# The second layer's down product as seven half-block products, three of them kept for the end of each tile

**Profiler page.** The page is one execution under the profiler, slowest core; times in us unless marked ns, Lnnn a source line. Parts: engine busy times, 40 slices in busy tenths (PEclk is TensorE's granted clock), DMA queues, the critical chain, the costliest instruction groups (busy, mean ns, idle before and its releaser), DMA issues.

```text
span 842.3 us, 14883 instructions
## 1 busy us (share of the span) xinstructions
PE 836.0 (99%) x5462; PEld 773.7 (92%) x5462; DVE 572.9 (68%) x1382; ACT 339.4 (40%) x841; POOL 133.6 (16%) x254
## 2 busy tenths in 40 slices
PE   8999999999999999999999999999999999999998
PEld 7999999999999999999999988888898898898887
DVE  7776676667667366667779676779665678665664
ACT  7666565565565354444445321224211123211111
POOL 6000000000000100522222222222222222222200
PEclk9999999999999999999999999999999999999999
DMA  6754368866454722989877865555845455654502
GB/s 233 268 158 144 112 210 300 287 222 222 157 170 151 233 93 75 298 252 284 254 213 229 250 201 146 142 144 138 248 117 123 115 119 145 161 125 100 127 12 75
DMA packets 81464, 148.58 MB, mean 176 GB/s; under 512 B 8432, under 2 KB 25584, under 8 KB 81392
## 3 DMA queue, kind: packets, MB, share of 16 engines
q1 hardware_dynamic: 49136, 88.89, 31.3%
q0 software_dynamic: 32256, 58.73, 27.8%
HBM read 107.23 MB, written 40.37 MB: 175 GB/s over the span
## 4 chain that ended last, share of the span: by engine, by line
PE 98%; DMA 1%; DVE 0%; SPq 0%; issue 0%; DVEq 0%; ACT 0%
PE hid L700 27%; PE hid L648 16%; PE acc L678 16%; PE acc L750 16%; PE acc L725 5%; PE bank_x L750 4%; PE bank_y L750 4%; PE bank_x L780 2%; PE bank_x L771 2%; PE bank_y L729 1%; PE bank_x L729 1%; DMA plain_mem<-in_v 1%; PE bank_x L835 1%; PE bank_y L835 1%; PE bank_x L700 0%; PE bank_y L700 0%
## 5 line engine op out<-in xcount | busy, mean ns | idle before, releaser
L700 PE MATMUL hid<-split_mem 128*128 128x384 f32 x1302 | 257.1, 335 | 0.0
L700 PEld LDWEIGHTS hid<-split_mem 128*128 128x128 f32 x1302 | 227.9, 188 | 15.5 <-issue 1.1
L623 POOL DMA_DIRECT2D split_mem<-factors_scratch x224 | 118.9, 535 | 657.2 <-PE hid L700 339.6
L1401 DVE TENSOR_TENSOR plain_mem<-hid,plain_mem 128x384 f32<-128x384 f32 x217 | 118.2, 554 | 109.4 <-PE hid L700 109.3
L1020 ACT ACTIVATE split_mem<-plain_mem 128x384 fp32r<-128x384 f32 x128 | 67.3, 526 | 279.9 <-DVE plain_mem L1412 278.9
L750 PE MATMUL acc<-w_out,split_mem 128*128 128x512 f32 x576 | 148.3, 393 | 0.0
L648 PE MATMUL hid<-split_mem 128*128 128x384 f32 (+2 forms) x780 | 147.2, 337 | 0.0
L678 PE MATMUL acc<-split_mem,w_out 128*128 128x384 f32 x768 | 145.1, 337 | 0.0
L648 PEld LDWEIGHTS hid<-split_mem 128*128 128x128 f32 x780 | 133.3, 188 | 2.5 <-issue 2.4
L678 PEld LDWEIGHTS acc<-split_mem,w_out 128*128 128x128 f32 x768 | 133.1, 188 | 1.2 <-issue 0.2
L750 PEld LDWEIGHTS acc<-w_out,split_mem 128*128 128x128 f32 x576 | 106.7, 188 | 16.9
(11 more groups left out here) (131 smaller groups left out, 839.3 us busy)
## 6 DMA issues: line engine op xcount, KB each, us to landing
split_mem<-factors_scratch POOLq DMA_DIRECT2D x224, 256.0 KB, 3.1
factors_scratch<-plain_mem SPq DMA_DIRECT2D x88, 256.0 KB, 3.1
plain_mem<-in_qk SPq DMA_DIRECT2D x15, 640.0 KB, 5.6
plain_mem<-in_v SPq DMA_DIRECT2D x18, 512.0 KB, 4.2
plain_mem<-in_w_in_a SPq DMA_DIRECT2D x24, 256.0 KB, 3.1
factors_scratch<-split_mem SPq DMA_DIRECT2D x24, 256.0 KB, 3.5
plain_mem<-x_scratch SPq DMA_DIRECT2D x8, 768.0 KB, 6.2
out<-plain_mem SPq DMA_DIRECT2D x17, 256.0 KB, 2.8
```

The lines of the kernel that those rows point to most:

```text
L623: pool.dma_start(ring[k % 2][:, n].rearrange("p w c -> p (w c)"), factors[(PER if w else 0) + c, PRODUCTS[n]]).then_inc(factor_cast[k % 2] ...
L700: mm = pe.matmul(product_bank(k, n)[:, 0:TILE], ring[k % 2][:, n, wi, cc * 128:(cc + 1) * 128], xc[n][:, xi, cc * TILE:(cc + 1) * TILE], s ...
L1401: dve.tensor_tensor(to, product_bank(k, made_by)[:, 0:TILE], of, ALU.add).then_inc(summed, 1)
```

**Timings so far.**

| what | value |
|---|---|
| median of 3 runs | 844.59 us (844.17 to 845.6) |
| the profiled execution's own time | not recorded apart from the timed runs |
| its span | 842.3 us |
| PE busy | 836.0 us (99%) |
| DVE busy | 572.9 us (68%) |
| ACT busy | 339.4 us (40%) |
| POOL busy | 133.6 us (16%) |
| DMA moved | 148.58 MB, mean 176 GB/s |
| chain of work that ended last | PE 98%, DMA 1% |
| granted TensorE clock | full in every slice of the span |

**Task.**

```python
def _moe_ref(x, w_in, w_out, s, b):          # layer one, 2304 tokens, 512 -> 2048 -> 512
    h = x @ w_in
    r = np.maximum(h, 0.0)
    g = s * (r * r) + b
    return (g @ w_out).astype(np.float32)

def _moe2_ref(x, w_in, w_out, alpha):        # layer two, the same sizes
    h = x @ w_in
    g = np.maximum(h, 0.0) + alpha * np.minimum(h, 0.0)
    return (g @ w_out).astype(np.float32)

x = attention(q, k, v)   # 4 x 8 heads, 576 positions, window of 64
x = _moe_ref(x, ...)
return _moe2_ref(x, ...)
```

**Change tried.** The down product of layer two is also made of seven half-block products per step, each of 9 matmuls of 256 columns (63 in a step for 36 of 512). Four of them (`live`) run in turn with the up product of the next step. The operands of the three others are kept in SBUF (`late`, in the place of the split `w_out`), and their 24 products run at the end of the tile (`deferred`, eight for each of three sums; the last eight beside the first step of the next tile). Their factors, sums and differences of blocks of `w_out`, are made by GpSimd during layer one (`make_down`), stored in DRAM (`down_factors`, 7 x 8 blocks of 256 KB) and fetched for every product into a ring of 14. GpSimd also makes the four sums of quarters of each step (`pair_sums`) and the factor sums of the next tile, both off DVE. The loads of the up product's factors move from GpSimd's queue to SyncE's. At the tile's end the partial sums are put together by DVE (`join`) and GpSimd (`join_sums`) and stored. Of DVE's work in a step, `sum_up` x7, `leak` x4 (with two buffers `under` in place of one) and four low steps stay; eight times three more low steps come at the tile's end.

```diff
+    LIVE, LATE, RING = 4, 3, 14
+    TURNS = 7 * PER
+    NV = NW - 1
+    HALF = DM // 2
...
+    def turn(k, i):
+
+        v, c = divmod(k - PER, PER)
+        return TURNS * v + LIVE * c + i
+
+    def late_turn(v, d, c):
+
+        return TURNS * v + LIVE * PER + PER * d + c
...
+            def load_factor(k, n):
+
...
+                sp.dma_start(ring[k % 2][:, n].rearrange("p w c -> p (w c)").bitcast(F32),
+                             factors[(PER if w else 0) + c, PRODUCTS[n]]).then_inc(factor_cast[k % 2][n], 16)
...
+            def load_down(q):
+
+                v, at = divmod(q, TURNS)
+                if at < LIVE * PER:
+                    c, i = divmod(at, LIVE)
+                else:
+                    i, c = divmod(at - LIVE * PER, PER)
+                    i += LIVE
+                if q >= RING:
+                    sp.wait_ge(f_used, q - RING + 1)
+                if v == 0:
+                    sp.wait_ge(full_kept, 64 * (c + 1))
+                    sp.wait_ge(high_kept, 96 * (c + 1))
+                sp.dma_start(w_ring[q % RING].bitcast(F32), down_factors[c, i]).then_inc(w_here[q % RING], 16)
...
-            def cast_factor(k, n):
...
-                    pool.wait_ge(product, 7 * (k - 2) + n + 1)
-                pool.dma_start(ring[k % 2][:, n].rearrange("p w c -> p (w c)"),
...
+            def down_round(at, of, done):
+                pool.wait_ge(down_step, done)
+                pool.tensor_copy(at.bitcast(F32R), of).then_inc(down_step, 1)
+
+            def down_rest(at, of, high, done):
+                pool.wait_ge(down_step, done)
+                pool.tensor_tensor(at, of, high, ALU.subtract).then_inc(down_step, 1)
...
+            def pair_sums(k):
+
+                p, (v, c) = k - PER, divmod(k - PER, PER)
+                a11, a21, a22 = quarters
+                if k == PER:
+                    pool.wait_ge(made_lo, NI)
+                    for b in range(4):
+                        pool.wait_ge(made_stored[b], 16 * made_so_far(NI, b))
+                pool.wait_ge(h_active, 4 * k + 2)
+                if p:
+                    pool.wait_ge(f_ready, live_ready(k - 1, 2))
+                pool.tensor_tensor(s3, a11, a21, ALU.subtract).then_inc(s_sums, 1)
+                pool.wait_ge(h_active, 4 * k + 3)
+                if p:
+                    pool.wait_ge(f_ready, live_ready(k - 1, 3))
+                    pool.wait_ge(s_sums, 4 * p - 1)
+                pool.tensor_tensor(s1, a21, a22, ALU.add).then_inc(s_sums, 1)
+                pool.wait_ge(s_sums, 4 * p + 2)
+                late_free(pool, v, c, 0)
+                pool.tensor_tensor(late[c][0], s1, a11, ALU.subtract).then_inc(s_sums, 1)
+                pool.wait_ge(s_sums, 4 * p + 3)
+                pool.wait_ge(h_active, 4 * k + 4)
+                late_free(pool, v, c, 2)
+                pool.tensor_tensor(late[c][2], late[c][1], late[c][0], ALU.subtract).then_inc(s_sums, 1)
...
+            def join_sums(v):
+
+                pool.wait_ge(joined, 6 * v + 2)
+                pool.wait_ge(bank_kept, 6 * v + 6)
+                pool.tensor_tensor(kept_sum[2], joint, kept_sum[2], ALU.add).then_inc(pool_joined, 1)
+                pool.wait_ge(pool_joined, 4 * v + 1)
+                pool.tensor_tensor(joint, joint, kept_sum[3], ALU.add).then_inc(pool_joined, 1)
+                pool.wait_ge(pool_joined, 4 * v + 2)
+                pool.tensor_tensor(kept_sum[3], kept_sum[2], kept_sum[3], ALU.add).then_inc(pool_joined, 1)
+                pool.tensor_tensor(kept_sum[1], kept_sum[2], kept_sum[1], ALU.subtract).then_inc(pool_joined, 1)
...
-            def gather(k, n):
-
-                w, c = divmod(k, PER)
-                a = ROWS[n]
-                if n == 0:
-                    pe.wait_ge(q_ready, 4 * k + 3)
-                if n == NO:
-                    pe.wait_ge(q_ready, 4 * k + 4)
-                if n == 0 and w == 1:
-                    pe.wait_ge(*split_count(NP + 2 * c + 1))
+            def live(k, i):
+
+                v, c = divmod(k - PER, PER)
+                q = turn(k, i)
+                pe.wait_ge(f_ready, q + 1)
+                pe.wait_ge(w_here[q % RING], 16 * (q // RING + 1))
                 if c == 0:
-                    pe.wait_ge(rows_act, NOB * (w - 1) + rows_order(w - 1).index(a) + 1)
-                for j in range(2):
+                    if v == 0:
+                        pe.wait_ge(rows_act, NOB)
+                    else:
+                        pe.wait_ge(joined, 6 * v)
+                for u in range(3):
+                    bank, opens = unit_at(i, u)
                     for m, (gi, wi) in enumerate(((0, 0), (0, 1), (1, 0))):
-                        mm = pe.matmul(rows_bank[a][:, :], gq[k % 2][j][:, gi, a * 128:(a + 1) * 128],
-                                       w_out[:, wi, 2 * c + j, :], start=(c == 0 and j == 0 and m == 0),
-                                       stop=(c == PER - 1 and j == 1 and m == 2))
-                if c == PER - 1:
-                    mm.then_inc(rows_done, 1)
-                elif n == NOB - 1:
-                    mm.then_inc(pair_down, 1)
+                        mm = pe.matmul(bank, parts[q % 8][:, gi, u * 128:(u + 1) * 128], down_w(q, wi),
+                                       start=(c == 0 and opens and m == 0), stop=(c == PER - 1 and m == 2),
+                                       skip_group_check=True)
+                mm.then_inc(f_used, 1)
+
+            def deferred(v, d, c):
+
+                q = late_turn(v, d, c)
+                pe.wait_ge(f_ready, q + 1)
+                pe.wait_ge(w_here[q % RING], 16 * (q // RING + 1))
+                if c == 0:
+                    if d == 0:
+                        pe.wait_ge(summed, 7 * PER * (v + 2))
+                    else:
+                        pe.wait_ge(bank_kept, 6 * v + 2 * d)
+                for u in range(3):
+                    bank = late_bank(d)[u // 2][:, HALF * (u % 2):HALF * (u % 2 + 1)]
+                    for m, (gi, wi) in enumerate(((0, 0), (0, 1), (1, 0))):
+                        mm = pe.matmul(bank, parts[q % 8][:, gi, u * 128:(u + 1) * 128], down_w(q, wi),
+                                       start=(c == 0 and u != 1 and m == 0), stop=(c == PER - 1 and m == 2),
+                                       skip_group_check=True)
+                    if u == 1 and c == PER - 1:
+                        mm.then_inc(late_done, 1)
+                mm.then_inc(f_used, 1)
...
-            for n in range(NOB):
-                gather(NK - 1, n)
+            for k in range(PER + 1, NK):
+                w, c = divmod(k, PER)
+                if c == 0:
+                    for n in range(PER):
+                        deferred(w - 2, 2, n)
+                        if n < 7:
+                            multiply(k, n)
+                else:
+                    multiply(k, 0)
+                    live(k - 1, 0)
+                    multiply(k, 1)
+                    live(k - 1, 1)
+                    multiply(k, 2)
+                    multiply(k, 3)
+                    live(k - 1, 2)
+                    multiply(k, 4)
+                    multiply(k, 5)
+                    live(k - 1, 3)
+                    multiply(k, 6)
+                if c == PER - 1:
+                    for i in range(LIVE):
+                        live(k, i)
+                    for d in range(2):
+                        for n in range(PER):
+                            deferred(w - 1, d, n)
+            for n in range(PER):
+                deferred(NV - 1, 2, n)
...
+            def high(q, of):
+                if q >= 8:
+                    act.wait_ge(f_used, q - 7)
+                elif q >= 4:
+                    act.wait_ge(rows_done, NOB)
+                else:
+                    act.wait_ge(pair_down, PER - 1)
+                act.activation(parts[q % 8][:, 0], of, ACT.Copy).then_inc(f_hi, 1)
...
+            def low(q, of):
+                dve.wait_ge(f_hi, q + 1)
+                dve.tensor_tensor(parts[q % 8][:, 1], of, parts[q % 8][:, 0].bitcast(F32), ALU.subtract).then_inc(f_ready, 1)
+
+            def live_low(k, i):
+                low(turn(k, i), summed_live(i))
+
+            def late_low(v, d, c):
+                low(late_turn(v, d, c), late[c][d])
...
-                place, below = hidden(k, n), scratch[:, 2]
+                place, below = hidden(k, n), under[n % 2]
                 dve.wait_ge(summed, 7 * k + (1, 4, 5, 7)[n])
-                if k >= 1 or n >= 1:
-                    dve.wait_ge(h_active, 4 * k + n)
+                dve.wait_ge(h_active, 4 * k + n - 1)
                 dve.tensor_scalar(below, place, 0.0, alpha[:, f:f + 1], ALU.min, ALU.mult).then_inc(h_below, 1)
                 dve.wait_ge(h_below, 4 * (k - PER) + n + 1)
...
+                tile = w - 1
                 sum_up(k, 0)
+                if k == PER:
+                    factor_low(1, 4)
+                if c == 0 and tile:
```

(153 more changed lines are left out.)

407 lines of the change are left out of this document (282 added, 125 removed).

**Estimate beforehand.** TensorE was taken to bound the kernel where the change acts: 844.6 - 19 (matmuls) + 7 (waits in steps) + 4 (tile ends), about 836 us, range 822 to 853; faster by over 0.2% had chance 0.68.

**Outcome.** Run time went up by 6.2%.

The kernel after takes 897.23 us (median of 4, 893.8 to 898.02), the kernel before 844.39 us: a ratio of 1.0618, interval 1.0598 to 1.0639. It is 53 us slower, where 8 us faster was forecast. The profiled execution took 897.54 us with a span of 895.7 us.

A forecast was written before the change was run, and what follows sets the result against it.

The forecast's parts named there:

- The price of a matmul of 256 columns: TensorE's down products in layer two: 0.120 us per matmul, at most 0.129; 63 of them take 7.56 us a step.
- The saving of 19 us in TensorE's work: Layer two's steps: 36 matmuls (8.34 us) replaced by 63 (7.56 us), saving 0.78 us a step, 19 us in all.
- the doubled factor loads in layer two: Factor transfers: expected to stay hidden, with no time added.
- VectorE's work per step: Layer two's steps: fixed work of 10.0 us stays, while a step with only four down products shortens from 15.7 to 11.7 us.
- the bank of the sixth up product: VectorE's 2.1 us in series against TensorE's 2.1 us of other work: some 0.35 us wait in most of 21 steps, 7 us.
- the worst case: Matmuls at 0.129 us, VectorE slowed by GpSimd holding TensorE 0.7 us per live step: about 858 us; any slower result 0.27.
- the three tile ends: Last quarters pass sum, leaky step and split with little TensorE work to hide them: 1 to 1.5 us each, 4 us.
- should stay hidden: GpSimd's work during layer one: expected hidden, with no time added.

**Why the prediction was wrong.**

The forecast was 836 us, 8 us faster; the change made the kernel 53 us slower (897.2 for 844.4 us).

**Main cause.** The change gives GpSimd four sums per step and others at the tile ends, all reading SBUF, and VectorE's operations that read two operands from SBUF (and the `tensor_scalar` of the leaky step) last longer while such a sum runs (1.0 to 1.2 us in the steps, 1.9 to 2.2 at the tile ends). At the same time a step became too short for that: VectorE's own operations of a step come to 10.0 us by their durations; they had 15.7 us before, and 11.6 us after, with the hold-ups on top. So TensorE waited for VectorE in nearly every step and at every tile end. Cutting GpSimd's sums in the steps to a few columns gave 24 us and shortened the step from 13.13 to 12.27 us; cutting its joining sums gave 12 us (25 and 10 us of it in layer two's own share of the profiles). The same kind of sum added to the kernel before, its result unused, cost that kernel 33 us, and fills of the same total length cost nothing. The remaining 0.7 us of a step are the order and length of VectorE's list. Moving half of the leaky step from VectorE to ScalarE, with one sum earlier, gave 34 us with all work kept, and the step fell from 13.13 to 11.57 us, TensorE's own pace.

**What was right.** The price of a matmul of 256 columns: 0.120 us forecast, 0.119 measured. The up product kept its 0.175. The saving of 19 us in TensorE's work is real: with one of VectorE's sums earlier, half of the leaky step on ScalarE and the tile ends reordered, TensorE was busy 352.1 us in layer two for 369.4 before, and layer two took 364.6 us for 372.5, the rest of the saving being eaten by waits at the tile ends. That the doubled factor loads in layer two stay hidden held too: with them cut to an eighth the steps kept their 13.1 us.

**The step that failed.** The prediction took VectorE's work per step at the durations of the kernel before ("10.0 us ... stays") and looked at one place, the bank of the sixth up product, where it gave TensorE a wait of 0.35 us in each of 21 steps, 7 us in all. At that place TensorE lost 0.24 us. The wait that counts stood at the next bank, that of the seventh up product: its sum comes on VectorE behind a leaky step and a split that first waits 0.59 us for ScalarE, and both had grown beside GpSimd's sums, from 0.41 and 0.55 to 0.92 us each. TensorE waited 1.07 us there, and a step took 13.13 - 11.6 = 1.5 us too long, 32 us over 21 steps. Of the 1.5 us, 0.86 went away with GpSimd's sums. On average the leaky step's first half went from 419 to 644 ns and the splits (the low steps of VectorE) from 554 to 727. A slowed VectorE stood in the prediction only as the worst case, at 0.7 us a step, half of what was measured; with matmuls of 0.129 us it gave 858 us, 39 us too low.

In the steps of layer two before, GpSimd did no sums, so the rows that the prediction used could not show the hold-up. The start of the same trace has one case, though. DVE, then POOL, in the kernel before:

```profile
20.23 1.11 DVE L1227 TENSOR_TENSOR w_out<-plain_mem,w_out 128x512 fp32r<-128x512 f32 x1 [0.29 <-ACT w_out L931]
```

```profile
20.88 2.04 POOL L602 TENSOR_TENSOR split_mem<-plain_mem,split_mem 128x128 fp32r<-128x128 f32 x4
```

VectorE's subtraction took 1.11 us there, beside GpSimd's; the median of the 32 like it is 0.69 us.

The Trainium skill (SBUF — State Buffer, section "Who interferes with whom") states that a VectorE instruction with two SBUF inputs contends with a GpSimd instruction that reads SBUF, not with one that only writes it, and that one with at most one SBUF input does not, outside the two-port modes. The runs agree: with sums of 0.86 us added to the kernel before, splits went from 554 to 935 ns and VectorE's sums that read one operand from PSUM stayed at 552; with fills of the same total length added, splits stayed at 553. The leaky step's `tensor_scalar` has one tensor input in SBUF and went from 419 to 626 ns beside the sums. The same section of the Trainium skill counts `tensor_scalar` among the operations that can enter a two-port mode, and says that such a mode contends with GpSimd. Beside the fills it rose to 432 ns only (the longest 711, for 423 before); in which mode it ran no run shows.

**Second term: the tile ends.** The prediction gave the three tile ends 1 to 1.5 us each, 4 us, for the last quarters on their way through sum, leaky step and split. Measured at each inner end: 1.8 us for the last step's split, 0.4 and 2.5 us for deferred splits held up by GpSimd's joining sums, 4.4 us for the last joins, which stood at the end of VectorE's list, and a lower granted clock behind the pauses (0.67 over the 2 us after the 4.4). At the last end it was 1.8 and 0.8 us. A change of VectorE's order there, with one of TensorE's waits set to the joins that it needs and no work removed, gave 19 us.

**Third term: layer one.** The prediction said GpSimd's work there "should stay hidden". It cost 8 to 10 us: with the making of the factors cut, arithmetic and transfers, the kernel after fell from 897.2 to 887.4 us and the version with the early sum, the moved half of the leaky step and the reordered tile ends from 846.6 to 838.7, and layer one ended at 345 us again. With the arithmetic alone cut it was 893.4 us, so the transfers may be the larger part; the share of each stays open, because that stage ends anywhere from 350 to 356 us in profiles of kernels that are alike in it.

**The sum.** 32 us in the steps, about 20 us of waits at tile ends, up to 11 us in layer one, and the slower clock (mean 0.990 for 0.999, about 8 us over the span) make about 71 us, against 897.2 - (844.4 - 19) = 72. That the two agree is in part luck: some of the clock's 8 us is already in the other terms, and layer one's share varies by 6 us.

**What stays open.** No version that keeps all work beat the kernel before. The best, with all these repairs and with the first down products waiting only for the banks that they write, took 845.3 us (ratio 1.0007, 0.9996 to 1.0017). How the making slows layer one, through VectorE or through stores that ScalarE waits for, is not shown.

**What to carry to other kernels.**

Before moving element-wise work from VectorE to GpSimd, look at what VectorE does at that moment: against operations with two SBUF operands it was not parallel work, and a GpSimd sum of 0.86 us made a VectorE operation of 0.55 us last up to 1.6. ScalarE took such work without any hold-up (614 to 621 ns in all 96 cases), at the price of two handovers; it paid 28 us where VectorE bound the step and cost 2 us where it did not.

When the engine at the limit is given less work, recount every other engine against the new, shorter step, look at every buffer that is passed on in it and not only at the first that comes to mind, and follow the order in which its results free the buffers; and where work is put off to the end of a tile, find the last result that the next tile waits for and put it first.

**What the runs showed that was not expected.**

- That VectorE was busy only 69% of the time (192.6 of 280 us in layer two) was no protection: four added GpSimd sums of 0.86 us per step made 16.69 us of a step of 15.7 in the kernel before, and cost 33 us in all, about a third of it at the tile ends and by the lower clock behind them. The likely reason, not tested, is that VectorE's sums are links of a chain that passes through only two PSUM banks.
- A fill by GpSimd left the two-operand operations of VectorE alone (553 and 558 ns), while tensor_scalar rose slightly, from 419 to 432 ns on average.
- A pause of TensorE could cost more than itself: behind 4.43 us of standing still the granted clock was 0.67 over 2 us, and nine matmuls took 1.67 us for 1.07. Not every pause did: behind 1.78 us at the first tile end 15 matmuls ran at full pace (2.27 us), behind the same 1.78 us at the second they took 2.69.
- The gains of the parts nearly added up: 34.4 and 19.2 us alone, 50.7 us together.
